# Convolution with a gated MLP on one core: all low passes of a down block ahead of its high passes

## The diff under test

The halves that stand together in a slot now form a run. Within a run all low passes come first and then all high passes; only the run that opens a group's output (chunk 0, half 0) has its high passes first, since these clear the banks. `bank_left`, `start` and `stop` move to the first and the last pass that touches a bank in the run. What follows the last group's slots is put into runs too.

```diff
-HALVES_IN_SLOT = [((-4, 1), (-3, 0), (-3, 1), (-2, 0)), ((-2, 1), (-1, 0), (-1, 1)), (), ((0, 0),)] + [
-    ((k, 1), (k + 1, 0)) for k in range(8)]
+RUNS_IN_SLOT = [(((-4, 1), (-3, 0)), ((-3, 1), (-2, 0))), (((-2, 1), (-1, 0)), ((-1, 1),)), (), (((0, 0),),)] + [
+    (((k, 1), (k + 1, 0)),) for k in range(8)]
+LAST_RUNS = (((8, 1), (9, 0)), ((9, 1), (10, 0)), ((10, 1), (11, 0)), ((11, 1),))
...
-                for i in range(2):
-                    p = (i + 2 * half + 2 * (j % 2)) % GT
-                    if half == 1:
-                        pe.wait_ge(bank_left, GT * slot(n, j) + 2 * (i + 1))
-                    both(p, hid_hi[j % RING], 2 * D, start=j == 0 and half == 0, stop=False)
-                    pair = both(p, hid_lo[j % RING], D, start=False, stop=j == MT - 1 and half == 1)
-                    if half == 0:
-                        for last in pair:
-                            last.then_inc(bank_left, 1)
-                if half == 1:
-                    pair[-1].then_inc(down_done, 1)
+            def down_pass(n, j, half, i, low, enters, leaves):
+                p = (i + 2 * half + 2 * (j % 2)) % GT
+                part, width = (hid_lo[j % RING], D) if low else (hid_hi[j % RING], 2 * D)
+                if enters and half == 1:
+                    pe.wait_ge(bank_left, GT * slot(n, j) + 2 * (i + 1))
+                for rows, t in ((LOWER, p), (UPPER, (p + 2) % GT)):
+                    last = nc.tensor.matmul(down_ps[:, t, 0:width], part[rows, t * P:(t + 1) * P],
+                                            down_w[rows, j, 0:width], start=enters and (j, half) == (0, 0),
+                                            stop=leaves and (j, half) == (MT - 1, 1))
+                    if leaves and half == 0:
+                        last.then_inc(bank_left, 1)
+                if leaves and half == 1 and i == 1:
+                    last.then_inc(down_done, 1)
+
+            def down(run):
+                for n, j, half, first in run:
+                    down_waits(n, j, half, first)
+                opens = run[0][1:3] == (0, 0)
+                for low in (False, True) if opens else (True, False):
+                    for n, j, half, _ in run:
+                        for i in range(2):
+                            down_pass(n, j, half, i, low, enters=low != opens, leaves=low == opens)
```

More of the change, by code:

```diff
@@ L431, in up, with down_waits @@
                 both(up_hi[2], tail_lo[par], stop=True)
-            def down(n, j, half, first=False):
+            def down_waits(n, j, half, first):
                 if half == 0:
@@ L465, in group @@
                         transposes(n + 1, 1 - par)
-                    for k, half in HALVES_IN_SLOT[j]:
-                        if k >= 0:
-                            down(n, k, half, first)
+                    for run in RUNS_IN_SLOT[j]:
+                        if run[0][0] >= 0:
+                            down([(n, k, half, first) for k, half in run])
                         elif not first:
-                            down(n - 1, MT + k, half)
+                            down([(n - 1, MT + k, half, False) for k, half in run])
             def difference(n, raw, hi):
@@ L496, in _ @@
             group(NG - 1, 1, final=True)
[L497 to L500, removed]
+            for run in LAST_RUNS:
+                down([(NG - 1, k, half, False) for k, half in run])
         @block.scalar
```

## What the kernel has to compute

```python
w = exp(weight_gen - max(weight_gen, -1)); w = w / (sum(w, -1) + 1e-9)  # (4, 4096, 8, 7)
# x: (4, 4096, 192), 6 zero rows ahead of each sequence; 8 heads of 24 channels
attn[b, s, h, :] = sum over k of w[b, s, h, k] * x_pad[b, s + k, h, :]
t = attn.reshape(16384, 192)
out = (silu(t @ w_gate) * (t @ w_val)) @ w_out    # w_gate, w_val: 192 x 1536, w_out: 1536 x 192
```

## The kernel as it stood

| | |
|---|---|
| median of 3 runs | 1303.59 us (1303.04 to 1303.99) |
| time of the profiled execution | 1303.63 us |
| its span | 1301.9 us |
| busy: TensorE matmul, TensorE weight load | 1270.6 us (98%), 1113.9 us (86%) |
| busy: VectorE, ScalarE | 974.0 us (75%), 644.6 us (50%) |
| `hid_hi` passes of the down blocks | 3072, 354 ns each in the mean |
| `hid_lo` passes of the down blocks | 3072, 247 ns each in the mean |

### Its profile

One profiled execution on the slowest core, in us unless ns is written; L12 is line 12 of the kernel. 1 busy time (PEld: TensorE's weight loads), 2 busy tenths in 40 slices (PEclk: granted clock), 3 DMA queues, 4 the chain that ended last, 5 costly groups with the idle time before them and its releaser, 6 DMA issues.

```text
span 1301.9 us, 33485 instructions
## 1 busy us (share of the span) xinstructions
PE 1270.6 (98%) x13467; PEld 1113.9 (86%) x13467; DVE 974.0 (75%) x1398; ACT 644.6 (50%) x1136; POOL 18.6 (1%) x29
## 2 busy tenths in 40 slices
PE   5899999999999999999999999999999999999998
PEld 3798888888988888898888888888888888888887
DVE  6978777777777786777778777787787777777743
ACT  5455546444554446444465454554455454544552
POOL 3200000000000000000000000000000000000000
PEclk9999999999999999999999999999999999999999
DMA  9110101110111110011101011101111100110000
GB/s 302 42 43 17 41 32 44 44 44 15 39 36 44 44 45 14 32 44 44 44 14 44 32 44 45 44 14 41 35 44 44 37 21 32 44 44 13 14 14 13
DMA packets 13162, 53.46 MB, mean 41 GB/s; under 512 B 1488, under 2 KB 4560, under 8 KB 12880
## 3 DMA queue, kind: packets, MB, share of 16 engines
q1 hardware_dynamic: 13008, 51.25, 11.5%
HBM read 38.66 MB, written 12.58 MB: 39 GB/s over the span
## 4 chain that ended last, share of the span: by engine, by line
PE 93%; DVE 1%; issue 1%; ACT 0%; DVEq 0%
PE ps L402 59%; PE ps L443 31%; PE ps L403 2%; DVE hid L719 1%; PE ps L373 1%; ACT silu L569 0%; DVE stat L698 0%; DVE out_sb L683 0%; ACT out_half L559 0%; DVE hid_lo L676 0%; DVE attn_main L656 0%; DVE stat L702 0%; DVE attn_tail L657 0%; DVE stat L700 0%; DVEq L718 0%
## 5 line engine op out<-in xcount | busy, mean ns | idle before, releaser
L569 ACT ACTIVATE silu<-ps 128x512 f32<-128x512 f32 x384 | 229.8, 598 | 608.2 <-PE ps L402 608.1
L719 DVE TENSOR_TENSOR hid<-ps,silu 128x512 f32<-128x512 f32 x384 | 264.3, 688 | 299.3 <-PE ps L403 221.1
L443 PE MATMUL ps<-down_w,hid_hi 64*128 64x384 f32 x3072 | 461.8, 354 | 0.0
L443 PE MATMUL ps<-down_w,hid_lo 64*128 64x192 f32 x3072 | 388.2, 247 | 0.0
L443 PEld LDWEIGHTS ps<-down_w,hid_lo 64*128 64x128 f32 x3072 | 296.1, 187 | 12.8
L443 PEld LDWEIGHTS ps<-down_w,hid_hi 64*128 64x128 f32 x3072 | 291.6, 184 | 14.0
L676 DVE TENSOR_TENSOR hid_lo<-hid,hid_hi 128x512 fp32r<-128x512 f32 x384 | 261.9, 682 | 0.1
L552 ACT CAST hid_hi<-hid 128x512 fp32r<-128x512 f32 x384 | 235.0, 612 | 4.2 <-DVE hid L719 4.2
L645 DVE TENSOR_TENSOR prod<-slab,probs 128x768 f32<-128x768 f32 x192 | 184.4, 961 | 4.5 <-POOL slab L340 0.4
L402 PE MATMUL ps<-xt_hi,up_hi 64*128 64x512 f32 x384 | 161.1, 420 | 11.7 <-DVE hid L719 10.3
L403 PE MATMUL ps<-xt_hi,up_hi 64*128 64x512 f32 x384 | 161.3, 420 | 0.0
(11 more groups left out here) (82 smaller groups left out, 2667.1 us busy)
## 6 DMA issues: line engine op xcount, KB each, us to landing
slab<-in_x SPq DMA_DIRECT2D x30, 960.0 KB
out<-out_sb SPq DMA_DIRECT2D x32, 384.0 KB, 2.3
probs<-in_weight_gen SPq DMA_DIRECT2D x1, 3136.0 KB, 11.0
slab<-in_x SPq DMA_DIRECT2D x2, 840.0 KB
up_raw<-in_moe_w_gate SPq DMA_DIRECT2D x12, 96.0 KB, 6.2
up_raw<-in_moe_w_val SPq DMA_DIRECT2D x12, 96.0 KB, 6.1
down_raw<-in_moe_w_out SPq DMA_DIRECT2D x1, 1152.0 KB, 8.1
probs<-in_weight_gen SPq DMA_DIRECT2D x1, 448.0 KB, 3.9
```

What stands on the lines that cost most here:

```text
L443: return [nc.tensor.matmul(down_ps[:, t, 0:width], hid_part[rows, t * P:(t + 1) * P], w[rows, 0:width], start=start, stop=stop) for rows, ...
L569: nc.scalar.activation(silu[j % 2][:], gate_ps[bank(par, j)], ACT.Silu).then_inc(silu_done, 1)
L719: nc.vector.tensor_tensor(hid[j % RING][:], value_ps[bank(par, j)], silu[j % 2][:], ALU.mult).then_inc(hid_done, 1)
```

## Expected

TensorE, with 93% of the chain of waits, was taken to bound the kernel. 1303.6 us plus 13 us for 62 bank waits and about 1 us at the end gave 1317 us, range 1290 to 1323 us.

## Measured

New time over old: 1.0115, so slower.

The kernel became slower: 1319.08 us in the median of four runs (1317.67 to 1319.59), against 1303.74 us before (1303.04 to 1303.99). The ratio is 1.0115, with a 95% interval from 1.0102 to 1.0127, which is 15.3 us.

What follows compares the result with a forecast made beforehand.

Steps and rivals of the forecast that it cites:

- the wait for the banks between two down runs that follow each other: Slots 0 and 1 of 31 groups, no up projection between runs: wait grows at 62 places, 13 us in all.
- The size of one wait: Low pass opening the second run waits for the third high pass, its neighbour for the fourth: 0.26 instead of 0.05 us.
- The four places at the end: Four places at the kernel's end with the same longer bank wait: about 1 us added.
- That the usual block stays as it was: Usual down block: each of four low passes still covers one load, so it keeps four times 0.28 us.
- The strongest way to the other side: Low passes in a row at 0.09 us save 23 us over some 384 blocks; ends near 1295 us; faster: 0.30.

## Looking back

### Why the prediction was right

The prediction was slower, 1317 us; the change measured 1319.08 us, 15.3 us over before. The range, 1290 to 1323 us, took in the opposite outcome as well, so it is the mechanism and the point forecast that the runs bear out.

**The main cause is the wait for the banks between two down runs that follow each other.** Before, the passes that leave a bank to the other row half were spread over the block, with a high and a low pass behind the first of them; in the new order they are the last two high passes, right ahead of the low passes that wait for them. The changed kernel's list of waits has 62 waits of a down pass's weight load for another down pass, 14.2 us in total; the kernel before has no such row. Each waiting load starts 0.09 us after the recorded end of the pass that leaves its bank. With two up passes (0.46 us) put between those runs, and nothing else altered, the time was 1304.97 us. With the old order put back in slots 0 and 1 and at the end alone, 1305.21 us; with it put back in all the other slots instead, 1317.82 us. No kernel that drops only the wait was run; that the wait and not the mere neighbourhood of the two runs costs the time rests on these starts.

**The size of one wait** was forecast at 0.26 us, less the 0.05 us lost already, so 0.21 us net. It came from the end of the third high pass (0.34 us after its start), 0.09 us until the load behind the wait begins, and 0.11 us until that load's pass streams. Measured net, slot 0 lost 0.23 us and the stretch from slot 1 to slot 3 lost 0.21 us. From the first to the last transposes, which hold 30 groups' pairs of these places, the trace grew from 1219.5 to 1233.0 us, 13.5 us; put on the 60 places alone, though all else in between is in it, that is 0.225 us each. 62 times 0.22 is 13.6 us, where the forecast had 13: the term was sized a little low. The four places at the end, forecast at about 1 us, cost 0.8: from the first up pass of the last slot to the end it is 13.39 us (1302.50 to 1315.89), against 12.58 before (1289.27 to 1301.86).

**That the usual block stays as it was** held nearly. The reasoning was that each low pass hides one weight load in either order, and that the load needs 0.11 us whatever stands around it. In the changed kernel four low passes in a row take 0.43 us, 0.107 us each, and in the second of two runs that follow each other one load begins 0.11 us after the other (670.89, 671.00). With their columns halved from 192 to 96 three of them still take 0.34 us, and the kernel wasn't faster (1322.0 us in one run). The Trainium skill, in "TensorE: Matmul & The Clock Gate", section "LDWEIGHTS (loading the stationary operand)", gives P / 1.2 ns for a load of P columns and says that the rows don't matter; for 128 columns that is 107 ns. The trace agrees for these loads of 64 rows in the distance from one load to the next, 0.11 us; the record of a single load is longer, 0.186 us in the mean.

**The strongest way to the other side**, that low passes in a row run at the 0.09 us that the records show between a low pass and its successor and so give back 23 us, fell with the same numbers. The 0.09 us is the distance between two recorded starts; the high pass behind it streams only when its own load is through, 0.11 us after the low pass began.

**What the sum missed** is about 1.3 us. Part of it is the size of the waits, above; the rest is a cost of the new order in the usual blocks, where the sum had zero. With the usual blocks alternating again the changed kernel was 1.3 us faster (four runs each, whose times overlap), and with only them in the new order the kernel was 1.5 us slower than before (interval of the ratio 1.0002 to 1.0021). That is about 0.04 us per group. Most usual slots take 3.22 us in both orders; the difference lies in slots 4 and 9. From the second up load of a slot to that of the next, in the median of groups 2 to 30, slot 4 takes 3.188 and 3.189 us with the old order in the usual blocks (before, and with it put back there) and 3.218 us with the new one (the changed kernel, that with up passes put between, and that with the old order in slots 0 and 1); slot 9 takes 3.201 and 3.205 us against 3.213 to 3.215. Of slot 4's 0.03 us, 0.01 is in the block; the rest is in its up passes, and why isn't shown. The profiled execution of the changed kernel also shows a granted clock of 0.91 between 20 and 60 us, part of it at the lower level of 1.2 GHz (0.59 from 40 to 44 us, after 4 us in which TensorE was busy for 2.2), where the one before, just as busy in those 4 us, shows 1.00, the level of 2.4 GHz. But another execution of it with a mean granted clock of 1.000 took 1319.59 us, so this doesn't explain the loss.

### What to carry to other kernels

When passes are grouped by kind, ask what each pass releases and not only what it costs: grouping pushes all releases to the end of the block, and whoever stands right behind it then waits for the pipeline to run out. Where a short pass is paced by the weight load of its successor, as here, a new order of the same passes wins nothing: passes of 96 and of 192 columns both took the 0.11 us of a load, so count such passes rather than their columns. Where a wait on TensorE's own passes can't be dropped, other independent passes between the release and the wait can cover it: here two up passes of 0.46 us covered the 0.23 us, and slot 0 was back at its 4.37 us of before.

### What the runs showed of the hardware

A wait of TensorE for its own earlier pass is dear beside the passes themselves: 0.34 us from the start of the releasing 384-column pass to its recorded end (670.46 to 670.80), 0.09 us until the waiting weight load began (670.89), and 0.11 us until its pass streamed, read as the start of the load behind it (671.00). Together that is 0.54 us, against 0.17 us from one such pass to the next. I had not expected that halving a pass's columns would give no time at all: at 96 and at 192 columns three low passes took 0.34 us.

In the traces before and after, none of the 13467 loads began before the pass ahead of it did. With its high weights already made, the first high load after four low passes started at 646.73, when the fourth low pass (646.70) had just begun. The Trainium skill, in "TensorE: Matmul & The Clock Gate", section "Step-by-step: what each phase is for", says that the next tile's weights load while the current matmul runs. The trace agrees, and shows how far that hides the load: a 384-column pass, 0.17 us from its successor, covers the 0.11 us of a load, and passes of 192 and 96 columns don't and follow each other 0.11 us apart.
